# Tiles 0 to 3 of attention and two feed-forward blocks in a new order on four engines

## The diff under test

The helpers, tiling, transfers and arithmetic stay. The lists of tiles 0 to 3 are written in a new order on TensorE, ScalarE, VectorE and GpSimd, and step_three is merged into first_steps. The second bias table, which tiles 1 to 5 and 7 to 11 use, is made in four parts of two heads each, and a mask of tile 1 waits for its own part alone. Who rounds what changes: ScalarE's early scalings go from six (tile 0 pairs 2, 3; tile 1 pairs 1, 2; tile 2 pairs 1, 3) to five ((0,0), (1,2), (2,3), (3,1), (3,0)); the second piece of w_in is rounded on GpSimd, and the queries of tile 2 swap engines. Masks of tiles 0 to 4 also wait for the exponentials that read the buffer they write. Of keep_warm there are 33 products in place of 32.

```diff
...
         return 2 * t + s - 5
+    ACT_KEYS = ((0, 0), (0, 1), (1, 0), (1, 1))
+    POOL_KEYS = ((2, 0), (2, 1))
+    ACT_QUERIES = ((0, 0), (2, 1))
+    POOL_QUERIES = ((0, 1), (1, 0), (1, 1), (2, 0))
+    ACT_NORMALISES = ((0, 0), (1, 2), (2, 3), (3, 1), (3, 0))
+    POOL_NORMALISES = ((0, 1), (0, 2), (0, 3), (1, 0), (1, 1), (1, 3), (2, 0), (2, 1), (2, 2), (3, 2), (3, 3))
+    ACT_WEIGHTS = (0, 4, 5, 6, 7)
+    POOL_WEIGHTS = (1, 2, 3)
     def queries_high(t, s):
-        u = 2 * t + s
-        return (early_q_hi_done, u // 4 + 1) if u in (0, 4) else (q_hi_done, u if u < 4 else u - 1)
+        if (t, s) in ACT_QUERIES:
+            return early_q_hi_done, ACT_QUERIES.index((t, s)) + 1
+        if (t, s) in POOL_QUERIES:
+            return q_hi_done, POOL_QUERIES.index((t, s)) + 1
+        return q_hi_done, len(POOL_QUERIES) + 2 * (t - 3) + s + 1
     def keys_high(t, s):
-        u = 2 * t + s
-        return (early_k_hi_done, u + 1) if t < 2 else (k_hi_done, u - 3)
-    ACT_NORMALISES = ((0, 2), (0, 3), (1, 1), (1, 2), (2, 1), (2, 3))
+        if (t, s) in ACT_KEYS:
+            return early_k_hi_done, ACT_KEYS.index((t, s)) + 1
+        if (t, s) in POOL_KEYS:
+            return k_hi_done, POOL_KEYS.index((t, s)) + 1
+        return k_hi_done, len(POOL_KEYS) + 2 * (t - 3) + s + 1
     def probs_ready(t, p):
         if (t, p) in ACT_NORMALISES:
             return early_probs_done, ACT_NORMALISES.index((t, p)) + 1
-        return probs_done, PAIRS * t + p + 1 - sum(x < (t, p) for x in ACT_NORMALISES)
+        if (t, p) in POOL_NORMALISES:
+            return probs_done, POOL_NORMALISES.index((t, p)) + 1
+        return probs_done, len(POOL_NORMALISES) + PAIRS * (t - 4) + p + 1
     def invs(t, g):
...
     def w_high(n):
-        return (pool_w_hi_done, n - 1) if n in (2, 3) else (w_hi_done, n + 1 if n < 2 else 2 * (n - 2))
+        if n in POOL_WEIGHTS:
+            return pool_w_hi_done, POOL_WEIGHTS.index(n) + 1
+        return w_hi_done, sum(1 if m < IN_PIECES else 2 for m in ACT_WEIGHTS[:ACT_WEIGHTS.index(n) + 1])
     def w_los(n):
...
                 ins.then_inc(late_table_step, 1)
                 pool.wait_ge(late_table_step, late_steps[0])
-            def late_tables():
+            far_f, dist, is_global = expd[:, 0:KEYS], expd[:, 256:256 + KEYS], expd[:, 512:512 + GLOBALS]
+            def late_distances():
                 pool.wait_ge(table_step, 8)
-                far_f, dist, is_global = expd[:, 0:KEYS], expd[:, 256:256 + KEYS], expd[:, 512:512 + GLOBALS]
                 late(nc.gpsimd.tensor_scalar(far_f, local_f, -FAR, FAR, ALU.mult, ALU.add))
                 late(nc.gpsimd.tensor_scalar(is_global, col_f[:, 0:GLOBALS], span_f[:, 0:1], None, ALU.is_lt))
                 late(nc.gpsimd.tensor_scalar(far_f[:, 0:GLOBALS], is_global, -FAR, FAR, ALU.mult, ALU.add))
                 late(nc.gpsimd.tensor_tensor(dist, far_f, rel_f, ALU.add))
                 late(nc.gpsimd.tensor_scalar(dist[:, 0:GLOBALS], far_f[:, 0:GLOBALS], 1.0, span_f[:, 1:2], ALU.mult, ALU.add))
-                for h in range(HEADS):
+            def late_table(p):
+                for h in (2 * p, 2 * p + 1):
                     nc.gpsimd.tensor_scalar(bias[1][:, h, :], dist, -slope(h) / SCALE, 0.0, ALU.mult,
                                             ALU.add).then_inc(late_tables_made, 1)
-                pool.wait_ge(late_tables_made, HEADS)
             late_steps = [0]
             flag()
...
                 normalise(i + 1, 0)
                 normalise(i + 1, 1)
-            late_tables()
+            late_distances()
             split_queries_high(1, 0)
-            normalise(0, 0)
+            late_table(0)
+            late_table(1)
+            late_table(2)
+            normalise(0, 1)
             split_queries_high(1, 1)
-            normalise(0, 1)
+            late_table(3)
+            normalise(0, 2)
+            split_in_high(1)
+            normalise(0, 3)
             split_in_high(2)
             split_in_high(3)
             split_keys_high(2, 0)
+            split_keys_high(2, 1)
             normalise(1, 0)
-            split_keys_high(2, 1)
-            split_queries_high(2, 1)
+            normalise(1, 1)
             normalise(1, 3)
+            split_queries_high(2, 0)
+            split_unit_keys(3, 0)
+            split_unit_queries(3, 0)
             normalise(2, 0)
             rstd(0)
-            split_unit(3, 0)
+            normalise(2, 1)
             normalise(2, 2)
-            split_unit(3, 1)
+            split_unit_keys(3, 1)
+            split_unit_queries(3, 1)
+            split_unit_keys(4, 0)
             rstd(1)
-            normalise(3, 0)
-            normalise(3, 1)
-            split_unit(4, 0)
+            split_unit_queries(4, 0)
+            split_unit_keys(4, 1)
+            split_unit_queries(4, 1)
             normalise(3, 2)
             normalise(3, 3)
-            split_unit_keys(4, 1)
+            normalise(4, 0)
             rstd(2)
-            split_unit_queries(4, 1)
-            normalise(4, 0)
             normalise(4, 1)
             for i in range(4, TILES):
                 step(i)
...
                 chunks = range(4 * r, 4 * r + 4)
                 if part != 1:
                     pe.wait_ge(u_lo_done, 2 * t + r + 1)
+                    if t == 0:
+                        pe.wait_ge(w_lo_done, w_los(5 + 2 * r))
                     if r == 0:
-                        if isinstance(t, int) and t == 0:
-                            pe.wait_ge(w_lo_done, w_los(5))
                         after(pe, x1_copied, t)
                 if part is not None:
                     chunks = chunks[2 * part:2 * part + 2]
...
             def first_steps():
+                keep_warm(5)
+                scores(0, 2)
+                keep_warm(2)
                 turn_probs(0, 0)
-                keep_warm(2)
-                values(0, 0)
-                keep_warm(2)
+                scores(0, 3)
+                keep_warm(8)
                 scores(1, 0)
                 turn_probs(0, 1)
+                values(0, 0)
+                turn_probs(0, 2)
+                values(0, 1)
                 scores(1, 1)
-                keep_warm(2)
-                values(0, 1)
-                turn_probs(0, 2)
-                keep_warm(1)
+                turn_probs(0, 3)
                 values(0, 2)
-                turn_probs(0, 3)
-                keep_warm(1)
+                scores(1, 2)
                 values(0, 3)
-                scores(1, 2)
                 scores(1, 3)
                 hidden_by_rows(0, 0)
+                hidden_by_rows(0, 1)
                 turn_probs(1, 0)
-                hidden_by_rows(0, 1)
+                hidden_by_rows(0, 2)
                 turn_probs(1, 1)
+                hidden_by_rows(0, 3)
+                turn_probs(1, 2)
                 values(1, 0)
-                hidden_by_rows(0, 2)
-                values(1, 1)
-                turn_probs(1, 2)
-                hidden_by_rows(0, 3)
                 scores(2, 0)
                 scores(2, 1)
+                values(1, 1)
+                turn_probs(1, 3)
                 values(1, 2)
-                turn_probs(1, 3)
+                scores(2, 2)
                 values(1, 3)
-                scores(2, 2)
+                scores(2, 3)
+                hidden_by_rows(1, 0)
+                hidden_by_rows(1, 1)
                 turn_probs(2, 0)
-                hidden_by_rows(1, 0)
-                scores(2, 3)
+                hidden_by_rows(1, 2)
+                turn_probs(2, 1)
+                hidden_by_rows(1, 3)
+                turn_probs(2, 2)
+                turn_u(0, 0)
                 values(2, 0)
-                turn_probs(2, 1)
-                hidden_by_rows(1, 1)
+                scores(3, 0)
+                scores(3, 1)
                 values(2, 1)
-                turn_u(0, 0)
-                hidden_by_rows(1, 2)
-                turn_probs(2, 2)
-                hidden_by_rows(1, 3)
-                values(2, 2)
-                scores(3, 0)
                 turn_u(0, 1)
                 turn_probs(2, 3)
+                values(2, 2)
                 project(0, 0)
+                scores(3, 2)
                 values(2, 3)
-                scores(3, 1)
-                pe.wait_ge(w_lo_done, w_los(7))
                 project(0, 1)
-            def step_three():
+                scores(3, 3)
+                hidden(2, 0)
                 turn_u(1, 0)
-                hidden(2, 0)
-                turn_u(1, 1)
                 turn_probs(3, 0)
-                scores(3, 2)
-                scores(3, 3)
                 hidden(2, 1)
                 turn_probs(3, 1)
+                turn_u(1, 1)
+                scores(4, 0)
+                turn_probs(3, 2)
+                scores(4, 1)
+                project(1, 0)
+                turn_probs(3, 3)
+                project(1, 1)
                 turn_x1(0)
-                project(1, 0, 0)
```

(147 more changed lines are left out.)

## The computation

```python
scores = scale * q @ k^T                     # 2 batches, 8 heads, 768 tokens, head size 64
scores += -slope[h] * dist ; scores = where(keep, scores, -1e9)   # keep: 8 global keys, 96 local ones
a = softmax(scores) ; x = a @ v              # x: 1536 x 512
h = x @ w_in ; solu = h * softmax(h)         # 1536 x 1024
ln = (solu - mean) / sqrt(var + 1e-6) * g_ln
x1 = ln @ w_out                              # 1536 x 512
h2 = x1 @ w2_in ; out = silu(h2) @ w2_out    # 1536 x 2048, then 1536 x 512
```

## Where the time went without the edit

| | |
|---|---|
| median of three runs | 523.35 us (521.9 to 523.89) |
| profiled execution, its own time | 522.06 us |
| span of its trace | 520.3 us |
| mean granted TensorE clock | 0.974 |
| TensorE (PE) busy | 492.9 us (95%) |
| VectorE (DVE) busy | 317.0 us (61%) |
| ScalarE (ACT) busy | 276.9 us (53%) |
| GpSimd (POOL) busy | 253.1 us (49%) |

### One profiled run, no edit

One profiled execution on the slowest core, in us unless ns is written; L12 is line 12 of the kernel. 1 busy time (PEld: TensorE's weight loads), 2 busy tenths in 40 slices (PEclk: granted clock), 3 DMA queues, 4 the chain that ended last, 5 costly groups with the idle time before them and its releaser, 6 DMA issues.

```text
span 520.3 us, 8098 instructions
## 1 busy us (share of the span) xinstructions
PE 492.9 (95%) x2768; PEld 424.4 (82%) x2768; DVE 317.0 (61%) x741; ACT 276.9 (53%) x606; POOL 253.1 (49%) x315
## 2 busy tenths in 40 slices
PE   7576869999999999999999999999999999999997
PEld 5454658888888888778889898899899899889896
DVE  7475884766675666675665565776455664454632
ACT  5475744765666475466484535454545533444422
POOL 7633645697787779663043443224442334442210
PEclk9768899999999999999999999999999999999999
DMA  8943051325523541521222220122204222210003
GB/s 218 252 157 98 5 157 46 107 54 141 151 66 89 150 126 48 131 73 46 82 81 82 83 81 10 72 82 81 82 20 168 97 82 81 82 64 19 0 1 121
DMA packets 21322, 46.64 MB, mean 90 GB/s; under 512 B 2784, under 2 KB 8352, under 8 KB 21280
## 3 DMA queue, kind: packets, MB, share of 16 engines
q1 hardware_dynamic: 21040, 45.50, 29.6%
q10 hardware_dynamic: 240, 0.61, 0.4%
HBM read 42.95 MB, written 3.15 MB: 89 GB/s over the span
## 4 chain that ended last, share of the span: by engine, by line
PE 60%; POOL 22%; DVE 9%; issue 7%; ACT 1%; POOLq 0%; ACTq 0%
PE hidden_ps L1159 23%; PE score_ps L1182 9%; POOL k_split L683 7%; POOL probs L721 6%; PE x_t_ps L1182 4%; PE x_ps L1182 4%; PE probs_t_ps L1182 4%; PE turn_ps L1182 4%; DVE solu L1786 3%; PE x_ps L978 3%; POOL k_split L681 3%; PE hidden_ps L933 2%; POOL q_lo L707 2%; PE hidden_ps L948 2%; PE probs_t_ps L887 1%
## 5 line engine op out<-in xcount | busy, mean ns | idle before, releaser
L849 POOL TENSOR_TENSOR wo_lo<-w_raw,wo_hi 128x512 fp32r<-128x512 f32 x32 | 41.4, 1314 | 145.4 <-ACT wo_hi L1456 145.4
L1468 ACT ACTIVATE act_hi<-mix_c 128x384 fp32r<-128x384 f32 x64 | 33.7, 526 | 96.5 <-DVE mix_c L1875 96.2
L721 POOL TENSOR_SCALAR probs<-probs,exp_inv 128x232 f32<-128x232 f32 x84 | 41.0, 505 | 51.8 <-DVE exp_inv L1634 51.8
L1278 ACT ACTIVATE probs<-logits,low_logit 128x232 f32<-128x232 f32 x96 | 45.6, 478 | 8.3 <-DVE low_logit L1621 8.3
L1875 DVE TENSOR_TENSOR mix_u<-hidden_ps,mix_p 128x384 f32<-128x384 f32 x16 | 8.9, 558 | 57.0 <-PE hidden_ps L1159 57.0
L978 PE MATMUL x_ps<-w_out_hi,u_hi 128*128 128x512 f32 x96 | 41.6, 433 | 1.1 <-DVE w_out_lo L1607 1.1
L1880 DVE TENSOR_TENSOR act_lo<-mix_c,act_hi 128x384 fp32r<-128x384 f32 x64 | 36.1, 567 | 6.3 <-ACT mix_c L1469 5.5
L978 PE MATMUL x_ps<-w_out_hi,u_lo 128*128 128x512 f32 x96 | 38.4, 400 | 0.0
L978 PE MATMUL x_ps<-w_out_lo,u_hi 128*128 128x512 f32 x96 | 38.1, 397 | 0.0
L887 PE MATMUL probs_t_ps<-identity,probs 128*116 128x128 f32 x192 | 30.5, 283 | 7.0 <-POOL probs L721 7.0
L1621 DVE CUSTOM_DVE_ANT_0 logits<-score_ps,bias 128x232 f32<-128x232 f32 x96 | 33.3, 394 | 3.5 <-issue 3.5
(11 more groups left out here) (205 smaller groups left out, 1543.3 us busy)
## 6 DMA issues: line engine op xcount, KB each, us to landing
w_raw<-w SPq DMA_DIRECT2D x16, 1024.0 KB, 5.0
v_sb<-v_win SPq DMA_DIRECT2D x22, 224.0 KB
k_raw<-k_t SPq DMA_DIRECT2D x20, 232.0 KB, 3.9
late_k_raw<-k_t SPq DMA_DIRECT2D x18, 232.0 KB, 4.0
out<-out_sb SPq DMA_DIRECT2D x12, 256.0 KB, 2.1
q_raw<-q_t SPq DMA_DIRECT2D x21, 128.0 KB, 3.7
late_q_raw<-q_t SPq DMA_DIRECT2D x18, 128.0 KB, 3.8
w_raw<-w_in SPq DMA_DIRECT2D x4, 512.0 KB, 8.9
```

The costliest lines, as they stand in the source:

```text
L721: last = nc.gpsimd.tensor_scalar(probs[p][:, e, :], probs[p][:, e, :], exp_inv[:, p, e:e + 1], 0.0, ALU.mult, ALU.add)
L849: nc.gpsimd.tensor_tensor(wo_lo[j % 2][:, c, :], w2_raw[j % 2][:, c, BANK:2 * BANK], wo_hi[j % 2][:, c, :].bitcast(F32), ALU.subtract).the ...
L1278: last = nc.scalar.activation(probs[p][:, e, :], logits[b][:, e, :], ACT.Exp, scale=-1.0, bias=low_logit[:, b, e:e + 1], accum_out=exp_sum ...
L1468: nc.scalar.activation(act_hi[c][:, :], mix_c[c][:, :], ACT.Silu)
```

## Forecast, written ahead of the run

TensorE was taken as full from 78 us on, with no engine full before. Terms of -4, -1, -2.5, -1.5 and +2 us, together -7 from 523.35 us, gave 516.5 us, range 510.5 to 521.5 us.

## On the chip

New time over old: 0.9699, so faster.

| | before | after |
|---|---|---|
| median | 523.61 us (4 runs) | 507.52 us (4 runs, 506.92 to 507.98) |
| ratio | | 0.9699, interval 0.9675 to 0.9722 |
| profiled execution, its own time | 522.06 us | 507.98 us |
| span | 520.3 us | 506.2 us |

The kernel became 16.1 us faster (14.1 us between the two profiled executions). I had forecast 7 us and a range that ended at 510.5 us.

A forecast was written before the change was run, and what follows sets the result against it.

The forecast's parts named there:

- direction and bottleneck: From 78 us TensorE is busy without a gap; reaching that state earlier shortens the run by as much; 0.76 for faster.
- The opening: Tile 0 up to its first hidden product: start at about 29.5 us, -4 us, and 1 us of clock taken back.
- the 1 us that I wanted back on them: First six hidden products: 2.93 us at the lower clock against 1.59 us later; fewer gaps ahead take back 1 us.
- the rest: Waits behind the first hidden product: -2.5 us for tile 2's k_split, -1.5 us for probs_t and its neighbours.
- the wait of 3.44 us: TensorE's wait for tile 2's k_split shrinks, as VectorE makes both halves ahead of that tile's masks: -2.5 us.
- This second term: TensorE's 2.87 us wait for probs_t and its neighbours give only -1.5 us, VectorE being busy 11.23 of 13 us.
- The size of the new waits: An order that is tighter everywhere makes new waits: +2 us.
- The slower kernel that I feared: GpSimd's w_in piece and nearly full VectorE starve TensorE 8 us, clock 5 us more: 527 us; slower by over 0.5%: 0.09.

## Afterwards

### Why the prediction was wrong

**The main cause.** The kernel is 16.1 us faster since TensorE waits less in tiles 0 to 2: up to the first hidden product of tile 2 its waits fall from 19.7 to 5.5 us, and that product starts 16.8 us earlier (64.71 against 81.54 us). A third is the opening, up to the first hidden product of tile 0: with the new lists there alone the kernel took 517.66 us, 5.5 us less than before. Two thirds lie behind it: with the new lists there alone it took 512.0 us, 11.2 us less. In that part two things held TensorE up. Splits (the making of rounded high and low parts) and masks stood in VectorE's list behind calls that waited for something else, and VectorE's roundings ran at the same time as GpSimd's splits and were stretched by them. Three moves on the kernel before at just these spots, with no work dealt anew, brought 7.6 of the 11.2 us (515.2 us).

**Right: direction and bottleneck.** I had said that TensorE is full from 78 us on and that an earlier arrival there shortens the run by as much. It does, less 2.7 us that are lost again behind the first hidden product of tile 2.

**The opening: near as a sum, in part by luck.** I gave it 5 us: 4 us for the first hidden product, at 29.5 us in place of 33.52, and 1 us of clock. The new opening alone measured 5.5 us, but its parts were others. There 3.3 us are the product's start at 30.24 us, and the other 2.2 us are for the most part clock: 0.94 granted from 26 to 39 us in place of 0.61. Both are mixes of the two levels, 2.4 and 1.2 GHz: the record of one hidden product is 0.39 us long at the first and 0.63 us at the second. In the new kernel itself the product starts at 30.48 us, 3.0 us earlier, the granted clock there was 0.69, and the first six hidden products still had records of 0.63 us or more, so the 1 us that I wanted back on them did not come.

**Wrong: the rest was put at 4 us and measured 11.2 us.** I gave 2.5 us to the wait of 3.44 us for the low part of tile 2's keys (k_split), and 1.5 us to the wait of 2.87 us for transposed probabilities (probs_t) and those around it, "since VectorE is busy 11.23 of 13 us there". This second term is the step that failed. Without that of 3.44 us, the waits between the first hidden product and that of tile 2 came to 7.4 us before and to 1.1 us after, so they gave 6.3 us in place of 1.5. I read a busy share as work. Part of it was waiting inside instructions: the norm of tile 0 (VectorE's scaling of SOLU's output) took 2.64 us and two pairs of w_out roundings (the low part of one piece of w_out, two instructions) took 2.79 and 4.00 us. The same instructions took 0.81, 1.41 and 1.55 us where GpSimd had no split beside them. The difference, 1.83 + 1.38 + 2.45 = 5.7 us, stood on the chain of waits. So VectorE had room where I saw none. Moving only the pair of 4.00 us, in the kernel before, to a place where GpSimd has a scaling and then nothing took 3.0 to 3.6 us off (519.21 us) and the whole wait of 2.87 us away. Moving only GpSimd's split away from the norm and the pair of 2.79 us took 2.3 us off (520.85 us) and the wait of 1.97 us away.

Two other terms were too small. The wait of 3.44 us went wholly. And I had counted clock in the opening alone: behind it the time from the first hidden product to that of tile 2 fell by 13.8 us, of which waits are 9.7 us and the other 4.1 us, as an estimate, for the most part clock: 0.84 to 0.95 granted in the stretches from 39 to 91 us before and 1.00 after. Behind the wait of 3.44 us the hidden products started 0.43 us apart, some 4 us later 0.23 us. No run changed the clock alone.

**Why that overlap costs.** The runs show it both ways. With GpSimd's split moved away from them the norm and the pair fell to 0.81 and 1.41 us, and VectorE's k_split, which it now ran beside, rose from 1.12 to 2.06 us; with the split put back into the new kernel the norm went from 0.94 to 2.67 us. GpSimd's own split takes 2.17 us undisturbed and 2.50 us beside the pair of 4.00 us. Masks, which read the scores from PSUM, took 0.39 to 0.40 us throughout. The Trainium skill, "SBUF — State Buffer", section "SBUF: two separate sides", says that VectorE and GpSimd share one pair of ports under an exclusive lock, held for a whole instruction, and that on VectorE operations in a two-port mode or with two SBUF inputs want it; the other side blocks. The traces agree: the norm that began at 57.88 us, 0.11 us after GpSimd's split of 2.19 us, ended 0.56 us after that split. By that rule I could have named the overlap before the runs.

**The size of the new waits.** I had put 2 us for waits that a tighter order makes. It was near, 2.7 us, but against gains that I had put at 9 us and that were 16.8 us by the first hidden product of tile 2. One of them, 1.18 us, is the same overlap once more: the norm of tile 1 takes 1.80 us beside a GpSimd split in the new kernel.

**The rivals.** The slower kernel that I feared, GpSimd starving TensorE by a piece of w_in ahead of the last scaling of tile 0, did not come: for that scaling TensorE waits 0.62 us. It waits 1.73 us for the one ahead of it, and 3.40 us for the same one where the new opening stood alone; the old opening had a wait of 4.72 us for its first scaling. That the opening carries all and the rest only shifts is refuted: with the new opening alone the waits of 3.44 and 3.00 us in the old rest are there.

**What stays open.** Of the 11.2 us behind the first hidden product, 3.6 us belong to moves and new shares that no run took apart. The overlap and the order of the lists cannot be summed cleanly either: a moved call changes both. With the split of tile 3 put back the new kernel lost 6.9 us, and 5.15 us of that is a wait for a scaling that stood behind the split. Why the granted clock from 26 to 39 us was 0.94 in one run and 0.69 in another with the same lists up to the first hidden product is not shown either.

### What to carry to other kernels

A busy share is no measure of room: compare the mean of the same instruction in other stretches first, and if it is stretched on VectorE or GpSimd, look at what runs beside it on the other of the two. In lists held together by semaphores, look for calls that stand behind one which waits for something they don't need; taking splits out from behind such a call, and VectorE's roundings out of the time of GpSimd's long splits, brought 7.6 us here with three moves. When such a call is moved, check what it now runs beside and what now stands behind it: the moves on GpSimd added waits of 1.4, 3.1 and 5.2 us. And read the granted clock behind a long wait too: here the 9.7 us of waits that went took some 4 us more with them, for the most part clock.

### What the runs showed that was not expected

- A scalar_tensor_tensor pair of 128x512 takes 1.41 us on VectorE alone and up to 4.00 us beside a GpSimd tensor_tensor of 64x928; a tensor_scalar of 128x1024 takes 0.81 us alone and 2.67 us beside it.
- GpSimd is stretched as well: in the new kernel three scalings from 31.56 us on, beside VectorE's k_split, w_in and w_out roundings, took 6.18 us, over 2 us each, where one took 0.90 us in the kernel before (at 63.63 us).
- The granted clock from 26 to 39 us was 0.61 before, 0.69 after, and 0.94 with the new opening and the old rest. TensorE was busy 12.70 of 13 us with 59 instructions in the new kernel and 12.20 us with 82 in the mixed one: at the lower clock its busy share is no measure of work either.
- The gains of the two halves added up within their intervals, 5.5 and 11.2 us against 16.1 us together, though every engine runs one list through both.
